# Attention and two expert layers on one core: the last scatters of the third batch, the steps of the weight splits, and the order of a batch's scatters

## The diff under test

The eight pieces of the first expert's split move: those at steps 0, 2 and 1 of the first, third and fourth pair of a batch go to step 2 of each of these pairs. A batch's third scatter now follows the copy of the last queries with one split between, its fifth moves into the next pair, and the waits for landed scatters ahead of copies and of the writing of tokens are set anew. In the third batch's last scatters, the second tile waits for no product with V, and the third, fourth and fifth wait together for one.

```diff
-    SPLIT_STEPS = [BSTEPS * b + STEPS * u + n for b in (1, 2, 3) for u, n in ((0, 0), (2, 2), (3, 1))][:2 * (F // P) // 2]
+    SPLIT_STEPS = [BSTEPS * b + STEPS * u + n for b in (1, 2, 3) for u, n in ((0, 2), (2, 2), (3, 2))][:2 * (F // P) // 2]
...
                     for part in range(4):
                         split_qk(pair, part)
+                        b = pair // NPAIR - 1
                         if part == 2:
-                            if pair > NPAIR and pair % NPAIR == 0:
-                                pool.wait_ge(scattered, (pair // NPAIR - 2) * (NI * 16) + 3 * 16)
+                            if pair > NPAIR and pair % NPAIR < 2:
+
+                                pool.wait_ge(scattered, (b - 1) * (NI * 16) + (2, NI)[pair % NPAIR] * 16)
                             copy_qlast(pair)
 
 
-                        b = pair // NPAIR - 1
                         if 0 <= b and pair % NPAIR == NPAIR - 1 and part == 3:
                             scatter_tile(b, 0)
-                        if 1 <= b and pair % NPAIR == 0:
-                            scatter_tile(b - 1, part + 1)
-                        if 1 <= b and pair % NPAIR == 1 and part == 1 and b + 1 < B:
-                            pool.wait_ge(scattered, b * (NI * 16))
-                            write_tokens(b + 1)
+                        if 1 <= b and pair % NPAIR == 0 and part != 1:
+                            scatter_tile(b - 1, 1 if part == 0 else part)
+                        if 1 <= b and pair % NPAIR == 1:
+                            if part == 0:
+                                scatter_tile(b - 1, NI - 1)
+                            if part == 3 and b + 1 < B:
+                                write_tokens(b + 1)
             for i in range(1, NI):
 
-                pool.wait_ge(pv_ready, STEPS * (PAIRS - 2) + 1 + i)
+                if i == 2:
+                    pool.wait_ge(pv_ready, STEPS * (PAIRS - 2) + 3)
                 scatter_tile(B - 2, i)
```

## What the kernel has to compute

```python
attn_out = _attn_ref(q, k, v)          # batch 4, 8 heads, 576 positions, head size 64, blocked causal mask
x = attn_out.transpose(0, 2, 1, 3).reshape(2304, 512)
# first expert layer: 8 experts, capacity 576 rows each, in order of the token
e = argmax(x @ w_gate); gate = softmax(x @ w_gate)[e]
x = gate * (relu(x @ w1[e]) @ w2[e])   # zero for a row beyond the capacity
# second expert layer: rows with x @ w_skip > 0 alone, the others pass unchanged
e = argmax(x @ w_gate2); gate = softmax(x @ w_gate2)[e]
out = x + gate * (relu(x @ w1b[e]) @ w2b[e])
```

## The kernel as it stood

| what | value |
|---|---|
| time, median of 3 runs (lowest to highest) | 680.09 us (679.43 to 680.19) |
| the profiled execution's own time | 680.36 us |
| its span | 678.8 us |
| TensorE matmul busy | 661.5 us (97%) |
| VectorE / ScalarE / GpSimd busy | 369.5 / 298.8 / 206.2 us |
| TensorE's share of the chain that ended last | 92% |
| DMA's share of that chain | 3% |
| mean granted TensorE clock | 0.992 |

### Its profile

One profiled execution on the slowest core, in us unless ns is written; L12 is line 12 of the kernel. 1 busy time (PEld: TensorE's weight loads), 2 busy tenths in 40 slices (PEclk: granted clock), 3 DMA queues, 4 the chain that ended last, 5 costly groups with the idle time before them and its releaser, 6 DMA issues.

```text
span 678.8 us, 17093 instructions
## 1 busy us (share of the span) xinstructions
PE 661.5 (97%) x5584; PEld 580.3 (85%) x5585; DVE 369.5 (54%) x1029; ACT 298.8 (44%) x713; POOL 206.2 (30%) x329
## 2 busy tenths in 40 slices
PE   7999999999999999999999999999999999999997
PEld 6788888788787888898899888888899899899996
DVE  3777878887888543367633367434721453411144
ACT  3777877888784122244422244113222352311233
POOL 5633436436332212322222212122122131112112
PEclk7999999999999899999999999999999999999999
DMA  8775768657532258510711148882365778711100
GB/s 169 185 193 132 199 182 216 161 128 187 130 105 76 88 126 297 189 42 24 243 63 43 47 153 305 315 316 94 121 230 176 271 282 317 261 31 48 45 18 34
DMA packets 95615, 105.89 MB, mean 156 GB/s; under 512 B 63757, under 2 KB 63757, under 8 KB 95568
## 3 DMA queue, kind: packets, MB, share of 16 engines
q1 hardware_dynamic: 84608, 81.03, 39.1%
q0 software_dynamic: 8912, 22.36, 10.2%
q10 hardware_dynamic: 2048, 1.87, 1.1%
HBM read 83.44 MB, written 28.63 MB: 165 GB/s over the span
## 4 chain that ended last, share of the span: by engine, by line
PE 92%; DMA 3%; issue 1%; DVE 1%; ACT 1%; ACTq 0%; POOL 0%; POOLq 0%; SPq 0%; DVEq 0%
PE ps L1573 33%; PE ps L1581 25%; PE ps L1468 8%; PE ps L1419 6%; PE ps L1443 5%; PE ps L1395 3%; PE ps L1475 3%; PE ps L1545 2%; PE ps L1409 2%; DMA rows<-queue 1%; PE ps L1551 1%; PE ps L1436 1%; PE ps L1559 1%; DMA queue<-pad 1%; DMA qn<-in_q 1%
## 5 line engine op out<-in xcount | busy, mean ns | idle before, releaser
L1573 PE MATMUL ps<-xT,w 128*128 128x128 f32 x1344 | 159.8, 277 | 1.2 <-issue 1.0
L1573 PEld LDWEIGHTS ps<-xT,w 128*128 128x128 f32 x1344 | 155.5, 192 | 5.1 <-issue 3.0
L1581 PE MATMUL ps<-w_hi,hT_hi 128*128 128x512 f32 x256 | 104.7, 409 | 0.5 <-DVE hT_lo L1089 0.3
L1581 PE MATMUL ps<-w_lo,hT_hi 128*128 128x512 f32 x256 | 100.3, 392 | 0.0
L1581 PE MATMUL ps<-w_hi,hT_lo 128*128 128x512 f32 x256 | 99.7, 389 | 0.0
L1300 ACT ACTIVATE hT_hi<-ps 128x512 fp32r<-128x512 f32 x64 | 37.9, 592 | 116.0 <-PE ps L1573 116.0
L1573 PE MATMUL ps<-xT,w_last 128*128 128x128 f32 x704 | 86.3, 277 | 0.3 <-issue 0.3
L1573 PEld LDWEIGHTS ps<-xT,w_last 128*128 128x128 f32 x704 | 82.3, 192 | 3.2 <-issue 2.5
L1089 DVE SCALAR_TENSOR_TENSOR hT_lo<-ps,hT_hi 128x512 fp32r<-128x512 f32 x64 | 44.2, 691 | 63.4 <-ACT hT_hi L1300 60.3
L1295 ACT ACTIVATE w_hi<-w2all 128x1024 fp32r (+1 forms) x48 | 47.0, 1046 | 62.4 <-PE ps L1581 56.5
L545 POOL DMA_INDIRECT out<-xs,idxo x32 | 37.3, 1167 | 110.2 <-DVE xs L1122 102.7
(11 more groups left out here) (198 smaller groups left out, 1028.9 us busy)
## 6 DMA issues: line engine op xcount, KB each, us to landing
w2all<-in_moe_w SPq DMA_DIRECT2D x10, 2048.0 KB, 15.2
w<-in_moe_w SPq DMA_DIRECT2D x7, 2048.0 KB, 8.9
rows<-queue POOLq DMA_DIRECT2D x36, 257.0 KB, 3.0
w2all<-in_moe_w SPq DMA_DIRECT2D x16, 512.0 KB, 4.8
w<-in_moe_w SPq DMA_DIRECT2D x12, 512.0 KB, 3.9
w_last<-in_moe_w SPq DMA_DIRECT2D x3, 2048.0 KB
qn<-in_q SPq DMA_DIRECT2D x32, 144.0 KB, 5.0
out<-pad SPq DMA_DIRECT2D x4, 1152.0 KB, 7.1
```

Source lines behind the costliest of these rows:

```text
L1573: last = mm(hTp[j // 4][:, j % 4, :], w1s[slot][:, c, j * P:(j + 1) * P], xT[:, c, :], start=(c == 0), stop=(c == DC - 1))
L1581: last = mm(yp, h_[:, j, :].bitcast(f32r), w_[:, j, :].bitcast(f32r), start=(j + n == 0), stop=(j == FC - 1 and n == 2))
```

## Timing with the edit

The kernel needs nearly the same time, 0.30% less.

| what | before | after |
|---|---|---|
| median (lowest to highest), 20 runs each | 680.44 us (678.46 to 683.21) | 678.68 us (677.18 to 680.50) |
| ratio after / before, 95% interval | | 0.9970 (0.9959 to 0.9981) |
| the profiled execution's own time | 680.36 us | 679.75 us |
| its span | 678.8 us | 678.2 us |
| mean granted TensorE clock | 0.992 | 0.999 |

The change makes the kernel 1.8 us faster, by 0.3%; 4.4 us had been forecast. The two profiled spans differ by 0.6 us only, because the profiled execution of after started 1.0 us later: its first attention rows reached TensorE at 25.05 us, those of before at 24.03 us, long ahead of anything that the change touches. From there on, times in the two traces are compared less this 1.0 us.

A forecast was written before the change was run, and what follows sets the result against it. The prediction took TensorE to bound the kernel, except at one seam where it idles before the first queue rows. Sum: 680.1 - 3.6 (seam) - 0.8 (weight splits) = 675.7 us, range 674.0 to 678.4.

The forecast's parts named there:

- bunched scatters: Third batch's last three scatters: landing together, they may queue behind each other; 3.6 of the seam's 4.2 us kept.
- weight splits: Around each batch's first split: three stalls of 0.47 us, 1.4 us in all, perhaps half returned; about 0.8 us gained.
- pause at the seam: After the last full attention steps: earlier scatters bring the first queue rows in time, removing 2.63 us of TensorE idling.
- clock's part: After the pause, TensorE's granted clock was 0.61 for 4 us; without the pause this drop goes too, 1.6 us.
- later work shifts as a whole: After the seam: TensorE is busy for 97% of the span, so later work should move earlier as a whole.
- reordered scatters and copies: Pool work around the last queries: lies a whole pair ahead of its use, so reordering it is worth nothing.

## Review

### Why the prediction missed

The prediction said 675.7 us with a range from 674.0 to 678.4; the kernel takes 678.68 us. The direction was right, and the gain, 1.8 us, is two fifths of the 4.4 us forecast. In the traces the gain is 1.65 us. Of the 2.75 us between that and the forecast, 1.39 us are the hold-up by the bunched scatters (1.99 us for 0.6), 0.93 us the weight splits and all else in attention ahead of that (0.13 us lost for 0.8 gained), and 0.43 us the pause (3.77 us for 4.2).

**The main cause.** The change issues the third batch's second scatter right behind its first, and its last three back to back, while products with V of the fifteenth pair still run. That ends a pause of TensorE, worth 3.77 us, and at the same time holds up the results of two products, the fifty-eighth and the sixtieth, which costs 2.0 us. With the new waits of these scatters alone the kernel is 1.7 us faster (ratio 0.9976), which is the whole effect; with the last scatter released one product earlier than in the kernel before, and no scatter starting while a product runs, it is 3.2 us faster (0.9950); with all four released at once the loss grows to 3.3 us, 1.3 us of it through a lower granted clock behind the hold-up, and no gain can be told (0.9990, from 0.9971 to 1.0009).

**The pause at the seam: right, with the clock's part too large.** Where attention's last steps meet the first queue rows, TensorE stood still before the change. The prediction took 2.63 us of idling and 1.6 us of clock drop from the old trace, 4.2 us, and kept 3.6 us. The stretch between the same two products of TensorE around it shrank from 8.29 to 4.52 us, by 3.77 us, and the granted clock stayed at 1.00, the 2.4 GHz level, where it had been 0.61 over 4 us, most of them at the 1.2 GHz level. The idling is the 2.63 us; what is left for the clock is 3.77 - 2.63 = 1.14 us, not 1.6. Outside the pause TensorE needed 8.29 - 2.63 = 5.66 us for this work before and 4.52 - 0.26 = 4.26 us after, so the lower clock had cost about 1.4 us; the 0.26 us are a new wait for a copy that takes part of it back. In one execution with the weight splits moved alone TensorE paused for 2.27 us at the same place and its clock didn't fall. That later work shifts as a whole was right as well: once the later start is taken out, the changed kernel is 1.65 us ahead at the end of attention and 1.6 us ahead at the end of the span.

**The bunched scatters: the step that failed.** The prediction said "three scatters landing together may queue behind each other" and set 0.6 us aside for it; the bunching cost 2.0 us. The prediction looked for the price in the landing, where there was none (3.1 us from the last issue to the load, 3.3 us before), and not on the engines during the issue. There VectorE could copy the result of the sixtieth product only at 215.40 instead of at about 214.0, and TensorE's next product waited 1.45 us for it; behind the fifty-eighth product 0.55 us were lost in the same way. The old waits, one product for each scatter, let each of these scatters start only once a product had ended. Removing them looked free because the trace of before shows there what the waits cost and not what they prevent.

**The weight splits: mis-sized.** The prediction expected 0.8 us from moving the pieces: three stalls of 0.47 us gone and half of it returned. TensorE did gain 0.52 us in each of three batches where they had been, but the first piece of each batch now stands in a step where VectorE works for the router, and costs 0.77 to 0.80 us there. With the moved splits alone the kernel takes as long as before (ratio 1.0008, from 0.9991 to 1.0026). At that step VectorE's piece meets a subtraction on GpSimd that started 0.03 us ahead of it, here in the second of the three batches:

```profile
130.19 1.45 DVE L943 TENSOR_TENSOR w_lo<-w2all,w_hi 128x512 fp32r<-128x512 f32 x1
```

```profile
130.16 0.94 POOL L500 TENSOR_TENSOR kT_lo<-whole,kT_hi 128x288 fp32r<-128x288 f32 x1 [2.10 <-ACT kT_hi L1227]
```

The piece takes 1.45 us beside that subtraction and 0.69 us in the median of its eight places; in the other two batches it takes 1.48 and 1.45 us, again beside one that began 0.03 to 0.04 us earlier. The 0.76 us that it takes longer are about the size of the whole price; a kernel that moves the piece clear of the subtraction wasn't run, so that this is the cause is likely and not shown. The Trainium skill, "SBUF — State Buffer", section "Who interferes with whom", has a VectorE instruction with both inputs in SBUF contend with a GpSimd instruction that reads SBUF, and has the order of issue decide which of the two waits. The trace agrees in kind: the piece came second and took 0.76 us longer, beside 0.91 us that were left of the subtraction.

**The reordered scatters and copies: right.** The prediction gave them no effect; with them alone the kernel shows none (ratio 0.9990, from 0.9969 to 1.0011), and the trace has the same distances at the start and at the last pair. Together with the moved splits the order may be worth a little: over attention up to the last pair TensorE fell back by 0.54 us with the splits alone and by 0.13 us with both, in one execution each.

**What stays open.** Why a scatter on GpSimd holds up a product isn't settled, nor what sets the size. The records end a matmul by a model, so they don't tell whether the product itself or the signal of its end came late. It isn't VectorE alone that waited: ScalarE, free at 215.54, got the transposes that TensorE had begun at 213.45 only at 216.18. The end of a scatter isn't what frees the copy: for the sixtieth product the copy began 0.02 us after the last scatter had ended on GpSimd, with the scatters in two pairs 0.61 us after it, with all four at once the fifty-ninth's 0.95 us after it, and for the fifty-eighth product 0.26 us before it.

In the last two pairs the hold-up came each time that a scatter, right behind another, started while a product ran or just as it ended, and never otherwise. In the middle of attention it is mixed. In the trace of before, a scatter that started within a product at 104.55 delayed nothing, and one at 156.64 left the copy 0.51 us behind the product's end (0.05 us with the new order of the scatters alone, where no scatter starts there), though it stood 1.16 us behind the scatter ahead of it and a subtraction lay between the two; TensorE lost 0.12 us by it and made it up. Transfers alone don't do it: with the scatters released one product earlier each, the DMA engines' share was 0.34 to 0.38 in each 2 us from 206 to 214, over the fifty-ninth and the sixtieth product, and neither copy waited. What GpSimd does in issuing a scatter wasn't tested apart from its transfers.

### What to carry to other kernels

A wait that paces one engine may be there for the others: before it is loosened, look at what runs on the engines during the time into which the work moves, and not only at when that work's result arrives. Early and bunched are two things; move the last piece forward by shifting each wait by one step before dropping waits altogether. And the price of moving small work is read at the step that it moves to, beside what the other engines do there.

### What the runs showed of the hardware that was not expected

- Indirect scatters of 128 rows that follow each other on GpSimd start 1.28 us apart, and the result of a product on TensorE can reach VectorE and ScalarE late beside them. Measured on VectorE's copy or on TensorE's next product, the delay was 0.6 us with the next scatter starting at the product's end, 1.1 us with one starting 0.07 us before it, 1.4 us with one starting 0.39 us before it and a third behind, and 2.9 us with one starting at the end and another behind. The first and the third delay came back within 0.06 us in another program. The Trainium skill, "SBUF — State Buffer", section "Who interferes with whom", says that TensorE and ScalarE wait on nobody there; these runs do not say that it was a port of SBUF, but the placing of GpSimd's scatters made TensorE's results late all the same.
- A pause of TensorE of 2.63 us was followed by a granted clock of 0.61 over 4 us, one of 2.44 us (new order alone) by 0.57 over 4 us, one of 2.27 us (splits alone) by no drop, one of 1.92 us (all four scatters at once) by 0.70 over 4 us, and one of 1.45 us (the changed kernel) by none. So the length of the pause alone doesn't tell. Each is one execution.
- A subtraction of two SBUF tensors on VectorE took 1.45 to 1.48 us instead of 0.69 us when a subtraction on GpSimd had begun 0.03 to 0.04 us before it, in all three batches.
